# Second matrix's second half rounded at the start of a turn instead of near its end

## The edit

In each turn of ScalarE and of VectorE, the call that rounds the second half of a second matrix is moved ahead of the work on h's and x's rows. On ScalarE it stands right behind relu, on VectorE at the very start of the turn. Nothing else is changed: the loads, their order, and TensorE's program are the same. The tail, where the last tiles are finished, keeps its order.

```diff
@@ ScalarE, tile(t, par, half, x, w, late)
                 relu(t, par)
+                if late:
+                    half_next_w2(t - 3, 1, 1 - par, half - 1 + par)
                 h_hi(t - 1, 1 - par)
                 if x:
                     x_hi(t + 2, par)
 
-                if late:
-                    half_next_w2(t - 3, 1, 1 - par, half - 1 + par)
                 if w:
                     split_next_hi(t, half + 1, s_w1_in[par], s_w1_hi, 0, W1C)
                 half_next_w2(t - 2, 0, par, half)
@@ VectorE, tile(t, par, half, x, w, late)
+                if late:
+                    split_next_lo(t - 3, s_w2_hi, s_w2, W1C, W2C, 1, PIECES)
                 h_tr(t - 1)
                 if x:
                     x_tr(t + 2, par, half + 2 + par)
                 h_lo(t - 1, 1 - par)
                 if x:
                     x_lo(t + 2, par)
-                if late:
-                    split_next_lo(t - 3, s_w2_hi, s_w2, W1C, W2C, 1, PIECES)
                 y_scale(t - 2, par, half)
                 if w:
                     split_next_lo(t, s_w1_hi, s_w1, 0, W1C)
```

## The computation

```python
for b in range(B):
    for s in range(S):
        fresh_e = int(np.argmax(logits[b, s]))
        e = fresh_e if s == 0 or local_gate[b, s] < 0.5 else prev_e
        prev_e = e
        h = np.maximum(x[b, s] @ w1[e], 0.0)      # w1[e]: 512 x 1024
        out[b, s] = p[e] * (h @ w2[e])            # w2[e]: 1024 x 512
```

## The kernel as it stood

| | |
|---|---|
| time, median of 3 runs | 464.45 us (462.17 to 470.81) |
| profiled execution, its own time | 466.32 us |
| its span | 464.6 us |
| granted TensorE clock, mean | 0.981 of full speed |
| busy TensorE / weight loads / VectorE / ScalarE / GpSimd | 92% / 73% / 66% / 49% / 64% |
| subtractions of weights (L1282) | 28, 63.4 us busy, 2292 ns each |
| copies of halves of the second matrix (L927) | 14, 26.7 us busy, 1910 ns each |

### Its profile

The page is one execution under the profiler, slowest core; times in us unless marked ns, Lnnn a source line. Parts: engine busy times, 40 slices in busy tenths (PEclk is TensorE's granted clock), DMA queues, the critical chain, the costliest instruction groups (busy, mean ns, idle before and its releaser), DMA issues.

```text
span 464.6 us, 13652 instructions
## 1 busy us (share of the span) xinstructions
PE 428.0 (92%) x3910; PEld 337.9 (73%) x3911; DVE 305.3 (66%) x510; ACT 228.9 (49%) x399; POOL 299.2 (64%) x321
## 2 busy tenths in 40 slices
PE   7999999999999888999799998998979989999983
PEld 4888888787767446786578886886757668788862
DVE  5678888787777786873726845682385587764540
ACT  3777877777766132354224642632262646434310
POOL 7878777786889026887554775886377646784211
PEclk9999999999999998999899999999997999999998
DMA  8989999999585592688459678863949897885430
GB/s 168 186 168 181 185 189 178 179 197 189 140 250 138 118 377 57 187 226 255 136 184 316 208 237 273 271 195 123 322 158 325 282 267 246 253 234 195 132 116 33
DMA packets 105740, 93.78 MB, mean 202 GB/s; under 512 B 49430, under 2 KB 84246, under 8 KB 105688
## 3 DMA queue, kind: packets, MB, share of 16 engines
q1 hardware_dynamic: 99960, 81.91, 66.7%
q0 software_dynamic: 5728, 11.30, 8.2%
HBM read 71.66 MB, written 22.82 MB: 203 GB/s over the span
## 4 chain that ended last, share of the span: by engine, by line
PE 35%; DVE 17%; issue 12%; DMA 10%; another core or an unknown queue 8%; DVEq 5%; ACT 4%; SPq 4%; ACTq 3%; POOL 0%; POOLq 0%
PE psum L1703 11%; DMA h_part<-h_rows 6%; PE psum L1423 4%; DVE h_raw L1308 4%; DVE w_ring L1282 3%; PE psum L1496 3%; PE psum L1511 2%; DVEq L1287 2%; PE psum L1459 2%; DVE x_raw L1296 2%; PE psum L1433 2%; PE psum L1405 2%; PE psum L1525 2%; PE psum L1589 2%
## 5 line engine op out<-in xcount | busy, mean ns | idle before, releaser
L749 POOL DMA_INDIRECT tile_bufs<-x_rows,from_part x96 | 117.1, 1220 | 55.3 <-issue 28.1
L1703 PE MATMUL psum<-w_ring,xg_t 128*128 x552 | 136.0, 402 | 8.3 <-issue 4.8
L1703 PE MATMUL psum<-w_ring,h_t 128*128 x552 | 133.7, 396 | 8.1 <-issue 6.0
L1703 PEld LDWEIGHTS psum<-w_ring,xg_t 128*128 128x128 f32 x552 | 106.1, 193 | 35.0 <-issue 12.6
L1703 PEld LDWEIGHTS psum<-w_ring,h_t 128*128 128x128 f32 x552 | 104.1, 190 | 34.8 <-issue 12.6
L1282 DVE TENSOR_TENSOR w_ring<-w_ring (+1 forms) x28 | 63.4, 2292 | 26.7 <-issue 18.0
L962 ACT ACTIVATE tile_bufs<-psum 128x512 f32<-128x512 f32 x46 | 25.0, 595 | 75.0 <-remote 41.0
L755 POOL DMA_INDIRECT out<-tile_bufs,to_row x23 | 28.0, 1219 | 46.1 <-DVE tile_bufs L1323 40.9
L970 ACT CAST h_t<-h_raw 128x512 fp32r<-128x512 f32 x46 | 27.2, 622 | 51.4 <-DVE h_raw L1308 43.3
L1308 DVE STREAM_TRANSPOSE h_raw<-h_part 128x512 f32<-128x512 f32 x46 | 30.0, 689 | 33.0 <-DMA h_part<-h_rows 30.8
L1315 DVE TENSOR_TENSOR h_t<-h_raw,h_t 128x512 fp32r<-128x512 f32 x46 | 29.0, 672 | 19.2 <-issue 10.2
(11 more groups left out here) (185 smaller groups left out, 615.5 us busy)
## 6 DMA issues: line engine op xcount, KB each, us to landing
w_ring<-moe_w SPq DMA_DIRECT2D x28, 1024.0 KB
h_rows<-tile_bufs SPq DMA_DIRECT2D x46, 256.0 KB
h_part<-h_rows SPq DMA_DIRECT2D x92, 128.0 KB
early<-q SPq DMA_DIRECT2D x32, 144.0 KB, 4.3
early<-k SPq DMA_DIRECT2D x32, 144.0 KB, 4.7
early<-v SPq DMA_DIRECT2D x16, 288.0 KB
x_rows<-early SPq DMA_DIRECT2D x48, 96.0 KB, 2.6
early<-v SPq DMA_DIRECT2D x32, 120.0 KB
```

The source lines that it names most:

```text
L749: pool.indirect_dma_start(xg[:, t % 2, s * 128:(s + 1) * 128], None, x_parts[:, :], bass.IndirectOffsetOnAxis(from_part[:, t, s:s + 1], 0) ...
L1703: ins = mm(bank[b][:, :], rows, w_ring[:, bass.ds(at + (off + c * width + n * 512), 512)], start=(c == 0 and k == 0), stop=(c == chunks - ...
```

## A guess before measuring

The prediction took TensorE as the bound in the changed stage, its products paced by when inputs are ready. Turn losses of 4 + 2 + 6 us against about 2 gained made it 10 us slower: 474 us, range 463 to 485.

## Timing with the edit

The edit cost 4.1% of the run time.

| | before | after |
|---|---|---|
| time, median of 10 runs | 465.84 us | 488.71 us (480.71 to 498.66) |
| ratio | 1 | 1.0411 (1.0351 to 1.0471) |
| profiled execution, its own time / span | 466.32 / 464.6 us | 500.18 / 498.4 us |
| granted TensorE clock, mean of the span | 0.981 | 0.954 |

The account below looks back on a forecast made before the run.

Parts of the forecast that it names:

- The mechanism forecast: In six turns, ScalarE and VectorE wait for the half's load first; copy, subtraction and relu's rows follow, some 7 us.
- the turn forecast at 4 us lost: Turn of 251 us: relu's rows ready at 262 where the product took them at 258.06, about 4 us lost.
- The last turn, forecast at 2 us lost: Turn of 422 us: the same sum gives 429.5 against 427.35, 2 us lost.
- The four turns whose load the trace of before does not show: Estimated 8 us from issue to landing: two lose 2 to 4 us each, one near nothing, one gains 2.
- The gain forecast from weights that are ready earlier: In the changed stage, VectorE's rounding holds TensorE back three times, 5.4 us together; most of it can go.
- a lower clock: Stalls may also lower TensorE's clock; no size given.
- later products would absorb some loss: Shifted TensorE products may absorb some of the loss; no size given.

## Afterwards

### Why the prediction named the right cause and too small a loss

Forecast were 474 us, some 10 us more than before, with 463 to 485 as the range; the median measured is 488.71 us.

**The main cause.** The changed kernel is slower because ScalarE and VectorE, which work in order, wait at the head of six turns for a 1 MB load that has not landed, and relu's rows, which the turn's second product needs, stand behind that wait. ScalarE's wait for this load went from 2.6 to 27.3 us, and TensorE's six second products start 14.2 us late in all (0.35 to 5.42 us each). With the load issued about a turn earlier, and the order as changed, the ratio to before went from 1.0411 (1.0351 to 1.0471) to 1.0003 (0.9939 to 1.0067), while the same early load with the order of before gave 1.0103 (1.0041 to 1.0165).

**The mechanism forecast, and its sum turn by turn.** The prediction took landing, plus 1.9 us of copy, 2.3 us of subtraction and 2.4 us of relu's rows, some 7 us with hand-overs, against the time the product wants them. That held: in the turn forecast at 4 us lost, the load landed 9.1 us after its issue, the product started 7.1 us behind that, and TensorE lost 3.50 us. The last turn, forecast at 2 us lost, lost 5.42: before, its load was issued 3.8 us ahead of relu (414.70 to 418.54), and after, 0.15 us behind it (442.82 against 442.67). How far a load is ahead of the turn that wants it was taken as fixed, and it moves with the rest of the schedule. The four turns whose load the trace of before does not show were put at 6 us lost and 2 gained; each of them lost, 0.35 to 2.08 us, 5.3 us in all. Over the six turns 12 us of losses were forecast and 14.2 came, so this was not the large error.

**The gain forecast from weights that are ready earlier.** Most of the 5.4 us that TensorE waited for rounded weights was expected to go, and 3.5 went: 1.9 us are left. With VectorE's order as before and ScalarE's changed, the wait was 5.7 us in that kernel's profile, so it is VectorE's move that buys this. The order buys what it was expected to buy, and pays more elsewhere.

**The step that failed: the sum stopped at the waits.** 14.2 lost less 3.5 gained is 10.7 us. That this is close to the forecast 10 is in part luck, since the errors in single turns cancel. The stage lost 21.8 us in the profiled execution. The prediction named a lower clock as possible and set against it that later products would absorb some loss; it gave neither a number, so both stood at nothing in the sum. No absorption shows in the total: TensorE's idle time grew by 14.5 us, 3.8 more than those 10.7, and its busy time by 7.3 (244.0 to 251.3). The granted clock in stretches of the kernel after, around the first of the six waits, shows one place (columns: stretch, length, busy of five engines, then granted clock, DMA share, GB/s):

```profile
265.00:271.00 6.00, 2.65 (x12) 1.87 (x10) 4.68 (x6) 2.79 (x4) 0.00 (x0) 1.00 0.14 51
271.00:275.00 4.00, 3.86 (x11) 3.05 (x12) 2.82 (x4) 3.12 (x3) 3.20 (x3) 0.61 0.57 165
275.00:279.00 4.00, 4.00 (x18) 3.28 (x17) 4.00 (x3) 1.64 (x3) 3.39 (x3) 0.96 0.37 115
279.00:284.00 5.00, 5.00 (x23) 4.12 (x22) 3.85 (x7) 1.81 (x3) 3.81 (x4) 1.00 0.80 215
```

TensorE stands idle for 3.5 us, then runs a stretch of 4 us with 11 matmuls at a mean clock of 0.61, most of it at the lower of its two levels (1.2 against 2.4 GHz), while 18 fit into the 4 us that follow. The product of 24 matmuls behind that wait took 7.34 us and the one behind the 5.42 us wait 7.17, where an undisturbed one takes 5.66: these two waits cost another 3.2 us. Behind the four shorter ones, of 0.35 to 2.08 us, the products took 5.76 or 5.77 us, so those were not paid twice. The very last product waited 1.5 us longer than before (2.92 against 1.40) and took 7.36 us against 5.79. That leaves 2.3 us of idle and some 2.5 us of busy time, spread over other products; no run says what brought them, or how much of them belongs to the change.

**What costs little.** The 4.2 us of copy and subtraction ahead of relu's rows cost little where the load has landed: with the early load and the changed order, four of the six second products did not wait, and two waited 1.70 and 1.25 us for relu's rows. And most of the harm needs VectorE's move: with ScalarE's move alone, which still waits for the load (up to 6.1 us in one turn, 15.5 in all), the kernel took 472.84 us, since VectorE then transposes h during the wait. VectorE's move alone was not run. Four runs between 463.89 and 476.19 us do not say how much of a loss is left. With h's rows first and the half ahead of x's rows alone it took 469.96 us (463.87 to 482.12): x's rows are not what was late.

The Trainium skill, "DMA: Bandwidth & Descriptors", section "Rules for kernel authors", says to issue a transfer early, compute, and wait on its semaphore late. This case agrees: the change put the wait early without moving the issue, and lost 4.1%; with the issue moved too, the ratio was 1.0003.

### What to carry to other kernels

Before moving an instruction ahead in an engine that works in order, look up when its input lands and not only how long it runs: everything behind it inherits its wait, here 7 us of rows behind a load. Price a long new wait of TensorE at more than its length: here the products behind waits of 3.50 and 5.42 us took 1.7 and 1.5 us longer, in part at the lower clock. And if a wait must move forward, move the issue of its load forward first, and time that alone as a control.

### What the runs showed of the hardware

Loads of the same 1 MB took from 4.93 to 9.39 us from issue to use in the chain of the kernel after, among other transfers, so one figure for all turns was too coarse. The Trainium skill, "DMA: Bandwidth & Descriptors", section "Bandwidth", gives 6.15 us for a transfer of 1 MB, measured through another path; the range here lies on both sides of it. Issuing both halves back to back, with the order of before, cost 1.0% (0.4 to 1.7%), which was not expected; the cause stays open.
